# Top-k attention with two MoE layers on one core: the first mask and its count as one sign pass of ScalarE, the pick between two operations of GpSimd, transposes first on TensorE, the scores of two heads formed together

## What was changed

The quick way becomes a function of its own, `attend_quick`; the slow way stays as it was.

- The mask of the scores below the 24th is no longer made by DVE. DVE only scales the 24th (`edge`, a TENSOR_SCALAR of one number a row, `edge_ready`), and ACT makes one pass with the function Sign (`take_sides`): +1 below the edge, -1 at or above it, into `side`, and the row's sum into `balance`. It stands in place of the pass that only counted. POOL multiplies the scores by `side`. The factors of `counts` are adapted to the sum.
- All runs one tile further ahead: in step t DVE makes the three rounds of tile t+2 and the candidates of tile t+3. POOL's order is mask(t), rest(t+2), and `rest` waits in addition for the pick of the tile ahead of its own.
- On DVE the maximum of `rests` and the pick stand earlier in the step; the final mask still closes it.
- On PE the transposes stand first in an iteration, then the values, then the scores, and these for two tiles at once: the same rows of both heads, their matmuls in turn on rows 0 to 63 and 64 to 127.
- The fifth transpose takes 128 columns instead of 64 (the rest is padding set once), and ACT copies a turned tile in one instruction instead of two.
- Thresholds and edges of all 144 tiles are kept and `check_quick` looks at them in ten instead of five instructions, the transpose included; the reduction per pair is gone.

```diff
-            def rest(t, s):
-
-                b = s % PB
-                pool.wait_ge(below_ready, t + 1)
-                at_least(pool, masked, t - 1)
-                pool.tensor_tensor(rests[:, s % 2, :], score[:, s % SB, :], work[:, b, :], ALU.mult).then_inc(rested, 1)
...
+            def rest(t, s):
+
+
+                pool.wait_ge(sided, t + 1)
+                at_least(pool, masked, t - 1)
+                at_least(pool, picked, t)
+                pool.tensor_tensor(rests[:, s % 2, :], score[:, s % SB, :], side[:, s % 2, :], ALU.mult).then_inc(rested, 1)
...
+            rest(0, 0)
+            rest(1, 1)
+            for t in range(TILES):
+                mask(t, t % WRAP)
+                if t + 2 < TILES:
+                    rest(t + 2, (t + 2) % WRAP)
...
-            def count(t, s):
-
-                b = s % PB
-                act.wait_ge(below_ready, t + 1)
-                at_least(act, kept, t - PB + 1)
-                at_least(act, counted, t)
-                act.activation(unread[:, :], work[:, b, :], ACT.Copy, accum_out=below[:, b:b + 1]).then_inc(counted, 1)
...
+            def take_sides(t, s):
+
+                act.wait_ge(edge_ready, t + 1)
+                at_least(act, rested, t - 1)
+                at_least(act, picked, t - PB + 1)
+                act.activation(side[:, s % 2, :], score[:, s % SB, :], ACT.Sign, bias=g["edge"][:, t:t + 1],
+                               scale=-EDGE_SCALE, accum_out=balance[:, s % PB:s % PB + 1]).then_inc(sided, 1)
...
+            for t in range(4):
+                save_scores(t, t)
+            for t in range(2):
+                negate_max(t, t)
+                exp(t, t)
+            take_sides(0, 0)
+            save_scores(4, 4)
+            take_sides(1, 1)
+            negate_max(2, 2)
...
+            def step(t, s, rest, chain, chunks):
+
+                c, sc = t + 2, (s + 2) % WRAP
+                a, sa = t + 3, (s + 3) % WRAP
...
+                if chunks:
+                    candidates(1, 2)
+                if rest:
+                    wait_all(dve, (rested, t + 1))
+                    dve.max(top[:, s % SB, SURE:TOPK], rests[:, s % 2, :]).then_inc(rest_found, 1)
+                if chain:
+                    wait_all(dve, (left_two, c + 1))
+                    dve.max(top[:, jc, 8:16], buf).then_inc(second_found, 1)
+                if rest:
+                    wait_all(dve, (rest_found, t + 1), (sided, t + 1))
+                    dve.scalar_tensor_tensor(out=pick[:, :], in0=g["counts"][:, :], scalar=balance[:, s % PB:s % PB + 1],
+                                             in1=top[:, s % SB, SURE - 1:TOPK], op0=ALU.is_equal, op1=ALU.mult,
+                                             accum_out=g["thr"][:, t:t + 1]).then_inc(picked, 1)
...
+                if chain:
+                    wait_all(dve, (sure_found, c + 1))
+                    dve.tensor_scalar(g["edge"][:, c:c + 1], top[:, jc, SURE - 1:SURE], EDGE, None, ALU.mult).then_inc(edge_ready, 1)
+                if chunks:
+                    candidates(7).then_inc(cand_done, 1)
+                if rest:
+                    wait_all(dve, (picked, t + 1))
+                    dve.tensor_scalar(rests[:, s % 2, :], score[:, s % SB, :], g["thr"][:, t:t + 1], None, ALU.is_ge).then_inc(kept, 1)
...
+            for t in range(TILES):
+                turn(t, t % WRAP)
+                if t >= 1:
+                    values(t - 1, (t - 1) % WRAP)
+                if t + 6 in first_of:
+                    scores(first_of[t + 6])
```

More of the change, by code:

```diff
@@ L44 @@
 AHEAD = 4
+EDGE_SCALE = 2.0**40 * (1.0 - 2.0**-24)
+EDGE = 2.0**40 * (1.0 - 2.0**-24)
+LEAST = 2.0**-60
+MANTISSA = 2**23 - 1
+TILES = PAIRS * NT
+UNITS = [(2 * c, 2 * c + 1) for c in range(FULL)] + [(2 * FULL,)]
 RANKED_TOGETHER = (2, 2, 2, 3)
@@ L66, in at_least, with wait_all @@
     eng.wait_ge(sem, value)
+def wait_all(eng, *counts):
+    for sem, n in counts:
+        eng.wait_ge(sem, n)
 def hold(eng, *counts):
@@ L132, in _ @@
         def _(dve):
-            dve.tensor_reduce(row_low[:, :], low[:, :], AX.X, ALU.min).then_inc(step, 1)
+            dve.tensor_reduce(row_low[:, :], bounds[:, :, :].rearrange("p b t -> p (b t)"), AX.X, ALU.min).then_inc(step, 1)
+            dve.tensor_scalar(digits[:, :], bounds[:, 1, :].bitcast(I32), MANTISSA, None, ALU.bitwise_and).then_inc(step, 1)
+            dve.wait_ge(step, 2)
+            dve.tensor_copy(digits_f[:, :], digits[:, :]).then_inc(step, 1)
+            dve.wait_ge(step, 3)
@@ L151, in stage_a @@
     out_ps = [bank[3][:, i, 0:VW] for i in range(2)]
-    const_set = g["const_set"]
     with ExitStack() as ctx:
         def sem(name):
-            return ctx.enter_context(nc.semaphore(name if quick else name + "_again"))
+            return ctx.enter_context(nc.semaphore(name + "_again"))
         def sb(name, shape, dt=F32):
-            return ctx.enter_context(nc.sbuf_tensor(name if quick else name + "_again", shape, dt))
+            return ctx.enter_context(nc.sbuf_tensor(name + "_again", shape, dt))
         def run(eng, program):
-            if quick:
+            flag = eng.value_load(g["again"][0:1, 0:1], min_val=0, max_val=1)
+            with eng.If_ne(eng.to_reg(flag), 0):
                 program()
[L164 to L167, removed]
         q_sb = [sb(f"q_sb{p}", [P, QW]) for p in range(2)]
@@ L283, in program @@
                 pool.wait_ge(ones_set, 2)
[L284 to L297, removed]
+                all_pairs(pool, pair)
             run(pool, program)
@@ L487, in quick_pair @@
-            def quick_pair(i, par, more):
-                at_least(dve, lows, i - 1)
-                for j in range(NT):
-                    left = 2 * NT if more else 2 * NT - (par * NT + j)
-                    quick_step(i * NT + j, par * NT + j, chain=left > 1, more=left > 2)
-                dve.tensor_reduce(g["low"][:, bass.ds(i, 1)], thr[:, par * NT:(par + 1) * NT], AX.X, ALU.min).then_inc(lows, 1)
-            def program():
-                if quick:
-                    dve.wait_ge(const_set, g["N_CONST"])
-                    quick_step(-1, -1, first=True)
-                    every_pair(dve, quick_pair)
-                    dve.wait_ge(lows, PAIRS)
-                else:
-                    all_pairs(dve, ranked_pair)
+            def program():
+                all_pairs(dve, ranked_pair)
@@ L556, in program @@
                     scores(j, j, 0)
-                (every_pair if quick else all_pairs)(pe, pair)
+                all_pairs(pe, pair)
             run(pe, program)
@@ L564, in is_first @@
     return isinstance(t, int) and t < n
-def every_pair(eng, pair):
-    for i in range(PAIRS):
-        pair(i, i % 2, i < PAIRS - 2)
 def all_pairs(eng, pair):
```

344 lines of the change are left out of this document (234 added, 110 removed).

## The computation

```python
def _attn_ref(q, k, v) -> np.ndarray:
    ...
    scores = scale * np.matmul(q, k.transpose(0, 1, 3, 2))
    kth = np.partition(scores, -top_k, axis=-1)[..., -top_k:-top_k + 1]
    mask = scores >= kth
    scores = np.where(mask, scores, -1000000000.0)
    scores = scores - np.max(scores, axis=-1, keepdims=True)
    attn = np.exp(scores)
    attn = attn / (np.sum(attn, axis=-1, keepdims=True) + 1e-09)
    return np.matmul(attn, v).astype(np.float32)
```

## Baseline

| | before |
|---|---|
| median of 3 runs | 1152.74 us (1150.1 to 1154.91) |
| the profiled execution: time / span | 1150.48 us / 1148.8 us |
| DVE busy, share of the span | 795.1 us, 69% |
| PE busy | 972.8 us, 85% |
| ACT busy | 559.3 us, 49% |
| POOL busy | 544.2 us, 47% |

### Its profile

How to read it: one execution, slowest core, us unless ns; L and a number is a source line. 1 busy time by engine, 2 the same in 40 slices (tenths; PEclk the granted TensorE clock), 3 DMA queues, 4 the chain that set the end, 5 groups by cost and what they waited for, 6 DMA issues and landing times. The chain is left out here.

```text
span 1148.8 us, 22766 instructions
## 1 busy us (share of the span) xinstructions
PE 972.8 (85%) x6187; PEld 805.9 (70%) x6187; DVE 795.1 (69%) x3415; ACT 559.3 (49%) x1442; POOL 544.2 (47%) x451
## 2 busy tenths in 40 slices
PE   7888888888887887887664899999999999999985
PEld 4666666666665666666443888898988989888874
DVE  6999999999999999998685352534435254352523
ACT  5888777887777877776221221212212121331211
POOL 4888888888888888887262011111111111441101
PEclk9999999999999999999885999999999999999997
DMA  2001111010111110100623101000000102200000
GB/s 66 28 29 33 33 34 34 12 33 23 34 33 33 34 32 13 31 3 2 232 83 133 52 19 38 10 27 18 18 18 18 37 9 100 91 18 17 21 10 7
DMA packets 38199, 43.66 MB, mean 38 GB/s; under 512 B 24785, under 2 KB 24785, under 8 KB 38098
## 3 DMA queue, kind: packets, MB, share of 16 engines
q1 hardware_dynamic: 34738, 32.06, 8.8%
q0 software_dynamic: 3360, 10.49, 2.8%
HBM read 70.84 MB, written 9.96 MB: 70 GB/s over the span
## 5 line engine op out<-in xcount | busy, mean ns | idle before, releaser
L258 POOL TENSOR_TENSOR rests<-score,work 128x576 f32<-128x576 f32 x144 | 232.7, 1616 | 110.2 <-DVE work L481 110.2
L425 DVE MAX8 cand<-score 128x8 f32<-128x72 f32 x1152 | 214.8, 216 | 9.3 <-ACT score L306 9.1
L536 PE MATMUL bank<-v_sb,prob_t 128*128 128x129 f32 (+1 forms) x1440 | 214.2, 286 | 0.0
L271 POOL TENSOR_TENSOR prob<-prob,rests 128x576 f32<-128x576 f32 x144 | 202.2, 1404 | 0.7 <-DVE rests L485 0.7
L536 PEld LDWEIGHTS bank<-v_sb,prob_t 128*128 128x128 f32 (+1 forms) x1440 | 184.3, 191 | 17.8 <-issue 0.2
L526 PE MATMUL bank<-ident,prob 128*128 128x128 f32 x576 | 95.7, 289 | 103.7 <-POOL prob L271 103.5
L518 PE MATMUL bank<-k_sb,q_sb 64*128 64x288 f32 (+1 forms) x576 | 176.7, 432 | 5.0 <-DMA k_sb<-k_t 4.7
L526 PEld LDWEIGHTS bank<-ident,prob 128*128 128x128 f32 x576 | 61.1, 142 | 168.5 <-POOL prob L271 168.5
L334 ACT ACTIVATE prob_t<-bank 128x512 f32<-128x512 f32 x144 | 86.1, 598 | 108.9 <-PE bank L527 108.8
L518 PEld LDWEIGHTS bank<-k_sb,q_sb 64*128 64x128 f32 (+1 forms) x576 | 100.2, 194 | 26.3 <-issue 6.7
L320 ACT ACTIVATE prob<-score,neg_max 128x576 f32<-128x576 f32 x144 | 110.5, 767 | 0.1
(11 more groups left out here) (177 smaller groups left out, 2134.3 us busy)
## 6 DMA issues: line engine op xcount, KB each, us to landing
raw<-w SPq DMA_DIRECT2D x22, 2048.0 KB
q_sb<-q_t SPq DMA_DIRECT2D x16, 320.0 KB, 3.0
k_sb<-k_t SPq DMA_DIRECT2D x16, 288.0 KB, 3.2
v_sb<-v SPq DMA_DIRECT2D x32, 128.0 KB, 2.3
x_rows<-x_n SPq DMA_DIRECT2D x16, 256.0 KB
win_sb<-w_in SPq DMA_DIRECT2D x1, 2048.0 KB, 8.2
wout_sb<-w_out SPq DMA_DIRECT2D x1, 2048.0 KB, 13.6
v_sb<-v SPq DMA_DIRECT2D x32, 16.0 KB, 2.1
```

What stands on the lines that cost most here:

```text
L258: pool.tensor_tensor(rests[:, s % 2, :], score[:, s % SB, :], work[:, b, :], ALU.mult).then_inc(rested, 1)
L271: pool.tensor_tensor(prob[:, b, :], prob[:, b, :], keeps, ALU.mult).then_inc(masked, 1)
L425: ins = dve.max(cand[:, s % 2, 8 * c:8 * c + 8], score[:, s % SB, c * CW:(c + 1) * CW])
L536: last = pe.matmul(out_ps[s % 2], prob_t[0:k, s % 2, c, :], v_sb[par][0:k, c, :], start=(c == 0), stop=(c == KC - 1))
```

## Measured

The edit saved 1.3% of the run time.

The changed kernel takes 1136.97 us (1136.35 to 1137.53, 4 runs), against 1152.43 us for the kernel before over its 4 runs here: a ratio of 0.9865 with a 95% interval of 0.9844 to 0.9887, so 15.5 us less. The profiled execution has a span of 1135.6 us.

A forecast was written before the change was run, and what follows sets the result against it. DVE's list bounds the kernel; afterwards the loop at 3.50 us a tile and its end give -26.7, the start +3.7, the check +1.3: -21.7 us, forecast 1130 us, range 1118 to 1145 (0.72), eight in ten 1112 to 1147.

The forecast's parts named there:

- the loop is pick, rest, final mask: DVE and POOL, one behind the other: 0.17 of 0.47 us off DVE's list comes through, 0.30 are stood out.
- R1: Rival: the final mask is not held up by POOL, DVE's list decides; 64 us less, 1086 us; chance 0.10.
- R2: Rival: DVE's 128x1 operation is held up during POOL's rest too; period 3.71, 8 us more, 1158.5; chance 0.07.
- R3: Rival: longer handovers, or the pick stands behind POOL's mask; period 3.65, no change, 1147 to 1156 us; chance 0.11.
- the bounds I gave it: ACT's sign pass: between 0.67 us, as the counting pass, and 0.78 us, as the exponential.
- the cover that the forecast named: ACT's work for POOL is due late: edge written at about 2.6 in a step, rest starts 2.7 us later.
- the period: Time per tile in the attention's loop: 3.50 us, range 3.42 to 3.60, instead of 3.67.
- the last two: Last two tiles of the attention, with no rest to come: about 5.3 us for both instead of 7.0.
- POOL's rest waits for it: with the same 0.08: Handover from DVE's pick to POOL's rest: 0.08 us, so rest starts at 1.86 and runs until 3.26.
- The start: Start of the attention: first sign pass at about 15.7, first final mask ends at 20.8 against 17.14, +3.7 us.
- The check: Check behind the attention: five more small operations of 0.17, some of them wider, +1.3 us.

## Afterwards

### Why the prediction was right, and by how much it was off

The mechanism was right: the loop is pick, rest, final mask, and the final mask stands in POOL's rest. The final mask is 0.91 us long instead of the forecast 0.82 (2.77 to 3.59), and ends 0.31 behind rest instead of 0.33. That it stands is shown three ways: an instruction ahead of it is free, a form of it that doesn't stand saves 14.5 us in spite of more work, and its place decides between 1099 and 1137 us. R1 (not held up) is out. R2 is out: the 128x1 operation is 135 to 153 ns all through the stage. R3's pick behind the mask happened only in the last three tiles (0.34, 0.80 and 0.56 us long), where the forecast had it. That PE's edits cost and brought nothing is shown for the pairing. It is only argued for the order on PE, the wider transpose and the single copy, which no run undid; nor was the step that all runs further ahead undone by itself. ACT's sign pass is 0.77 us instead of 0.67, at the other end of the bounds I gave it, and had the cover that the forecast named.

The term that was mis-sized is the period: 3.50 forecast, 3.56 measured over the same 141 intervals, which is 8.3 us; the last two took 6.1 us instead of 5.3. What was wrong in the period is the handover "POOL's rest waits for it: with the same 0.08". It is 0.18. The 0.08 was read at mask(t), which waits for the late semaphore at the head of its list; rest waits for it at the end of its list. Written first, the same wait hands over in 0.08. With that, the 141 intervals are 3.47 us each, 0.03 below the forecast, so the order of the waits accounts for the whole miss and a little more. The rest of that step was some hundredths better than forecast (pick at 1.52 for 1.54, its second row over at 1.74 for 1.78). From the start of the first final mask to that of the last the sum is -17.6 us (525.45 to 507.9) where -26.7 was forecast.

The start was better than forecast: the first final mask ends at 19.2 (18.3 + 0.9), +2.0 us instead of +3.7. The first sign pass began at 13.8, not 15.7. The forecast overlooked a term here. In the kernel before, ACT's table load of 1.28 us stood between the first scores and their copy; now it is done while ACT still waits for them, and the first copy starts at 7.30 instead of 8.35 (the first row is of the kernel before, the second of the changed one):

```profile
7.05 1.28 ACT L306 ACT_TABLE_LOAD   x1 [6.93 <-PE bank L518]
```
```profile
0.82 1.28 ACT L297 ACT_TABLE_LOAD   x1 [0.70 <-PEq L1595]
```

How much of the gain this is was not measured. The fourth copy ends at 12.1 instead of 14.0, and the exponentials start behind it. With the scores formed one tile at a time the first sign pass starts as early (13.4), so this isn't the pairing; what else in the new order brings the later scores forward was not tested. The check is +1.4 (2.58 us from its first DVE row to its last, 1.16 before), forecast +1.3.

As the 507.9 us are counted from the start of the first final mask, what belongs in the sum is its start, +1.7 us (18.3 for 16.62); the forecast took its end, and so counted in addition the 0.3 us by which the first mask is longer. -17.6 + 1.7 + 1.4 = -14.5, against -13.2 in the spans and -15.5 in the medians; the microsecond between them lies in the later stages and wasn't followed. So the loop and its end missed by 9 us, and the start, which came out 2 us better for reasons that the forecast doesn't name, hid part of that: this much of the nearness to 1130 is luck. The forecast also mixed two bases, by 2.3 us: 1130 and the upper end 1145 start from the median, the lower end 1118 and the rivals' 1086 and 1158.5 from the profiled execution.

What I had not seen is what the same rows offered: if the final mask stands because it comes behind the start of rest, it can be put ahead of it; that is worth more than twice the change (38 and then 46 us against 15.5).

### What to carry to other kernels

A VectorE that is busy 100% may be standing: compare each operation's duration with its shortest, and see what GpSimd does where it is longer. Before an operation of VectorE is moved or removed, lay those that can be held up (here the wide TENSOR_SCALARs and the pick, which reads two tensors) beside GpSimd's operations on the time axis. Then put each in a gap, or give it a lead over GpSimd's start; a tenth of a microsecond was enough here, a hundredth was not. Where an instruction of GpSimd waits for several semaphores, write the one that comes last first, and see afterwards that no lead is lost by it: it gained 12.2 us in one kernel here and cost 173 in another.

### What the runs showed of the hardware

- A wide f32 TENSOR_SCALAR of VectorE that comes during GpSimd's TENSOR_TENSOR ends 0.31 us behind it (own time 0.50); the other way round GpSimd's operation is lengthened by 0.25 us (1.66 for 1.41). The Trainium skill (SBUF — State Buffer, § SBUF: two separate sides) says that whichever starts first has the ports for its whole instruction. The trace agrees in kind, but not to the last 0.2 us (the mask, with 0.50 of its own, ends 0.31 behind), and a row that starts 0.01 us earlier can still lose.
- The place of a wait in the list of one GpSimd instruction is worth 0.09 to 0.10 us (from the end of the row it waits for to its own start 0.17 to 0.18 with the wait at the end of the list, 0.08 at the head). Why, no run shows.
- Where GpSimd waits for nothing but its own last operation, it starts 0.14 us behind that row's end (without the wait for the pick: 304.47 + 1.40 to 306.01). Two of its operations without such a wait follow one another 0.03 us before the end of the first row.
- Over 20 to 500 us the scores of about 135 tiles keep PE busy for 106.1 us with two heads in turn, on rows 0 to 63 and 64 to 127, and for 161.5 us with one tile at a time. In the timeline the eight matmul records of a pair lie within 1.44 us (303.82 to 305.26), the four of one tile alone within 1.13. The first two rows are of the changed kernel, the last of the one that forms the scores of one tile at a time:

```profile
303.82 0.51 PE L437 MATMUL bank<-k_sb,q_sb 64*128 64x288 f32 x1
...
304.13 1.13 PE L437 MATMUL bank<-k_sb,q_sb 64*128 64x288 f32 x7
```
```profile
303.67 1.13 PE L437 MATMUL bank<-k_sb,q_sb 64*128 64x288 f32 x4
```
